# Transform and expert kernel: the loads of the next batch's input move from SyncE's queue to ScalarE's

## The diff under test

The helper that issues the five loads of one half's input now takes the queue as an argument. SyncE still issues the loads of batch 0; all later ones are issued by ScalarE. ScalarE issues half 1 of batch b+1 after the last copy of half 0 of batch b, and half 0 of batch b+2 after the last copy of half 1 of batch b, each time behind a wait on `x_used`; half 0 of batch 1 is issued ahead of the first body. SyncE's loop holds the eight weight pieces alone. ScalarE's loop covers one batch less, and its last two batches are written out behind it.

```diff
+            def load(queue, h, batch):
+                src = batch.rearrange("(j p) m -> p j m", p=P)
+                for a in range(3):
+                    group = a if h == 0 else 2 - a
+                    b = 0
+                    while b < 8:
+                        j = (8 * a + 3 * b) % J
+                        n = min(8 - b, (J - 1 - j) // 3 + 1)
+                        at = (group * 8 + b) * P
+                        queue.dma_start(xin[h][:, at:at + n * P].rearrange("p (b m) -> p b m", m=P),
+                                        src[:, j:j + 3 * (n - 1) + 1:3, h * P:(h + 1) * P]).then_inc(x_loaded[h], 16)
+                        b += n
...
-                load(0, x[0, :, :])
+                load(sp, 0, x[0, :, :])
...
-                load(1, x[0, :, :])
+                load(sp, 1, x[0, :, :])
...
                 def batch_loads(b):
-                    for h in range(2):
-                        split_pieces(b, (4 * h,), False)
-
-                        sp.wait_ge(x_used[h], b + 1)
-                        following = x[b + 1:b + 2, :, :] if isinstance(b, int) else x[bass.ds(b + 1, 1), :, :]
-                        load(h, following.rearrange("o n m -> (o n) m"))
-                        split_pieces(b, range(4 * h + 1, 4 * h + 4), False)
+                    split_pieces(b, range(8), False)
...
-                def body(b, first, last):
+                def load_ahead(h, b):
+
+                    act.wait_ge(x_used[h], b)
+                    following = x[b:b + 1, :, :] if isinstance(b, int) else x[bass.ds(b, 1), :, :]
+                    load(act, h, following.rearrange("o n m -> (o n) m"))
+
+                def body(b, first, last, more):
...
                         nc.scalar.activation(vt[h][:, VCOLS - 1:VCOLS], midbank[:, 256 + h:257 + h], ACT.Copy).then_inc(mid_v_evacuated, 1)
+                        if h == 0 and not last:
+                            load_ahead(1, b + 1)
+                        if h == 1 and more:
+                            load_ahead(0, b + 2)
...
-                body(0, True, False)
-                with act.Fori(1, B - 1) as b:
-                    body(b, False, False)
-                body(B - 1, False, True)
+                load_ahead(0, 1)
+                body(0, True, False, True)
+                with act.Fori(1, B - 2) as b:
+                    body(b, False, False, True)
+                body(B - 2, False, False, False)
+                body(B - 1, False, True, False)
```

More of the change, by code:

```diff
@@ L374, in gate_columns @@
                                      src.rearrange("p (c n) -> p c n", n=E)).then_inc(wg_stored, 16)
[L376 to L388, removed]
                 sp.dma_start(ident[:], ident_in).then_inc(const_in, 16)
```

## The computation

```python
X = np.fft.fft(x, axis=1); X = np.fft.fft(X, axis=2); X = X.real       # x: (8, 3072, 256)
x = X.reshape(8 * 3072, 256)
for layer in (1, 2):
    # layer 1 normalises x and the expert embeddings and divides by tau; layer 2 uses x @ w_gate
    probs = softmax(logits); e = argmax(logits, axis=1)
    out = probs[e] * (np.maximum(x @ w1[e], 0) @ w2[e])                # w1: 256 x 1024, w2: 1024 x 256
    x = out
```

## The kernel as it stood

| | us |
|---|---|
| median of 3 runs | 2904.26 |
| lowest and highest of the runs | 2899.26, 2907.20 |
| span of the profiled execution | 2900.7 |
| VectorE busy in the span | 1317.6 (45%) |
| ScalarE busy in the span | 1168.6 (40%) |
| TensorE matmuls busy in the span | 2682.5 (92%) |
| GpSimd busy in the span | 628.6 (22%) |

### Profiler output for the unedited kernel

The page is one execution under the profiler, slowest core; times in us unless marked ns, Lnnn a source line. Parts: engine busy times, 40 slices in busy tenths (PEclk is TensorE's granted clock), DMA queues, the critical chain, the costliest instruction groups (busy, mean ns, idle before and its releaser), DMA issues. The chain is left out here.

```text
span 2900.7 us, 64470 instructions
## 1 busy us (share of the span) xinstructions
PE 2682.5 (92%) x22938; PEld 2432.5 (84%) x22938; DVE 1317.6 (45%) x3980; ACT 1168.6 (40%) x2543; POOL 628.6 (22%) x639
## 2 busy tenths in 40 slices
PE   6777776499999999999999979999999999999998
PEld 5676675499899999999999968999999999999997
DVE  8888876144444444444444433333232323333332
ACT  3554455144443444444444423333343333333332
POOL 2445554211111111111111111111111111111111
PEclk9887897799999999999999989999999999999999
DMA  9567773426454536363545232254241523254220
GB/s 287 161 166 202 203 208 123 138 88 212 128 188 159 179 114 224 100 202 90 201 137 188 70 123 70 67 199 137 94 174 43 202 66 116 67 199 155 81 97 28
DMA packets 250174, 412.26 MB, mean 142 GB/s; under 512 B 41354, under 2 KB 192671, under 8 KB 236704
## 3 DMA queue, kind: packets, MB, share of 16 engines
q1 hardware_dynamic: 221568, 332.60, 36.8%
q0 software_dynamic: 28320, 75.94, 7.6%
HBM read 776.27 MB, written 133.29 MB: 314 GB/s over the span
## 5 line engine op out<-in xcount | busy, mean ns | idle before, releaser
L1139 DVE SCALAR_TENSOR_TENSOR m_hT_low<-m_hbank,m_hT_high 128x512 bf16<-128x512 f32 (+1 forms) x824 | 554.0, 673 | 1387.0 <-ACT m_hT_high L1252 1387.0
L1321 PE MATMUL m_hbank<-m_xT_low,up_high 128*128 128x256 bf16 (+1 forms) x3296 | 755.8, 272 | 0.0
L1323 PE MATMUL m_hbank<-m_xT_top,up_low 128*128 128x256 bf16 (+1 forms) x3296 | 746.0, 270 | 0.0
L1341 PE MATMUL m_ybank<-down_high,m_hT_low 128*128 128x264 bf16 (+1 forms) x3184 | 732.7, 278 | 0.0
L1343 PE MATMUL m_ybank<-down_low,m_hT_high 128*128 128x264 bf16 (+1 forms) x3184 | 728.8, 272 | 0.0
L1252 ACT ACTIVATE m_hT_high<-m_hbank 128x512 fp32r<-128x512 f32 (+1 forms) x824 | 480.2, 583 | 575.9 <-PE m_hbank L1323 575.7
L1318 PE MATMUL m_hbank<-m_xT_high,up_high 128*128 128x256 f32 (+1 forms) x3296 | 588.8, 301 | 6.0 <-DVE m_xT_low L1127 6.0
L1284 ACT ACTIVATE m_yr<-m_ybank,m_meta 128x264 f32<-128x264 f32 (+1 forms) x398 | 169.0, 474 | 778.7 <-PE m_ybank L1343 778.7
L1318 PEld LDWEIGHTS m_hbank<-m_xT_high,up_high 128*128 128x128 f32 x3296 | 443.2, 190 | 17.6 <-DVE m_xT_low L1127 7.2
L1338 PE MATMUL m_ybank<-down_high,m_hT_high 128*128 128x264 f32 (+1 forms) x3184 | 432.5, 288 | 1.0 <-issue 1.0
L1112 POOL DMA_INDIRECT records<-m_yr,m_idx x199 | 193.5, 972 | 1003.3 <-DVE m_idx L1197 915.6
(11 more groups left out here) (194 smaller groups left out, 2202.1 us busy)
## 6 DMA issues: line engine op xcount, KB each, us to landing
up_high<-w_high SPq DMA_DIRECT2D x210, 1024.0 KB, 6.4
down_high<-w_high SPq DMA_DIRECT2D x103, 1056.0 KB
up_low<-w_low SPq DMA_DIRECT2D x210, 512.0 KB, 8.3
down_high<-w_high SPq DMA_DIRECT2D x104, 1024.0 KB, 5.6
down_low<-w_low SPq DMA_DIRECT2D x103, 528.0 KB
down_low<-w_low SPq DMA_DIRECT2D x104, 512.0 KB, 7.0
m_xt<-records SPq DMA_DIRECT2D x192, 258.0 KB, 3.1
m_raw<-in_weights SPq DMA_DIRECT2D x66, 249.0 KB, 3.0
```

The source lines that it names most:

```text
L1139: nc.vector.scalar_tensor_tensor(hT_low[:, j % 2, 2 * i:2 * i + 2, 0:w], hbank[i][:].rearrange("p (c t) -> p c t", c=2)[:, :, 0:w], 0.0, h ...
L1321: nc.tensor.matmul(h, top_half(up_high[:, j % 2, at:at + P]), xT_low[:, c, 0:w], start=False, stop=False, skip_group_check=True)
L1323: done = nc.tensor.matmul(h, up_low[:, j % 2, at:at + P], xT_top[:, c, 0:w], start=False, stop=(c == 1), skip_group_check=True)
L1341: nc.tensor.matmul(y, hT_low[:, j % 2, c, rows], top_half(down_high[:, j % 2, cols]), start=False, stop=False, skip_group_check=True)
```

## On the chip

Change in run time: +0.64%.

| kernel | median us | lowest, highest | runs |
|---|---|---|---|
| before | 2902.74 | 2899.26, 2907.20 | 4 |
| after | 2920.13 | 2917.30, 2927.22 | 4 |

The ratio is 1.0064, with a 95% interval of 1.0048 to 1.0080: slower by 17.4 us. The profiled execution's span went from 2900.7 to 2915.5 us, and VectorE's last butterfly sum over the input, near the end of the part that the change touches, comes 17 us later (the last instruction that reads `xin` into `wsum` begins at 463.7 us, before at 446.7). The expert layers begin later by that.

The account below looks back on a forecast made before the run. The prediction took a GpSimd-VectorE loop to pace each transform batch, with ScalarE's delays absorbed and only earlier store landing counting: 7 x 0 to 0.5 us, say 2 us gained. It forecast 2902 us, within 2886 to 2916.

Parts of the forecast that it names:

- The loop: Transform stage: GpSimd's 24 indirect stores (about 35 us), their landing (about 5 us), then some 24 us waiting for VectorE pace each batch.
- the size of the hold: ScalarE, twice a batch: five load issues cost 3 to 6.4 us, estimated from SyncE's rows.
- this earlier passing of the pieces: SyncE's queue: 6.4 us less issue per half passes weight pieces on earlier, cutting part of ScalarE's 30.4 us of waits, off the loop.
- a gain of 2 us: Transform stage: last stores land up to 0.5 us earlier, 7 x 0 to 0.5 us, 0 to 3.5 us, say 2.
- the absorption: End of half 1: 2.4 us of ScalarE's idle time and VectorE's 5.5 us store wait cover the issues and delayed `ab` copies.
- The way to slower that the prediction named: ScalarE's issues block 6.4 us or more, `ab` and squares come too late for routing: 7 x 2 = 14 us, 2918 us; slower by over 0.3%: chance 0.23.
- The end of half 0: ScalarE: 8.9 us of idle time ahead of the next bank absorbs the delay from the issues there.
- The stores: End of each batch's indirect stores: as weight pieces' transfers end sooner, the last stores may land up to 0.5 us earlier.

## Review

### Why the prediction was wrong

The main cause of the 17 us is that ScalarE is held for about 10 us in most batches by the five load issues at the end of half 1, ahead of its copies of `ab` (the second transform's rows, which VectorE combines), for which VectorE then waits: those issues alone on ScalarE made the kernel slower by 0.69%, the issues at the end of half 0 alone made it faster by 0.26%, and the kernel before with a 9.9 us hold of ScalarE at that place and no change of the loads was slower by 1.53%.

**The loop.** The prediction said that the batch is paced by a loop of GpSimd's stores, their landing, VectorE's combination and routing, and the next destinations. The waits of the kernel before agree. After the change VectorE waits 40.5 us for `ab` and 11.7 for the landing, where it was 10.3 and 36.2.

**The first step that failed** is the size of the hold: the prediction let five issues cost ScalarE 3 to 6.4 us, an estimate from SyncE's rows. They measured 9.2 to 10.9 us in four of the six batches that issue there, 5.2 in one, and in one they were not felt. SyncE had paid 6.4 us in the batch that was read (6.0 to 7.8 in five batches), in an order in which its next weight pieces stood behind the loads in the same queue, so that it sent nothing else meanwhile. The change takes the loads out of that queue, and SyncE issues the stores and loads of pieces 1 to 3 at the very time at which ScalarE issues. With SyncE's pieces held back until ScalarE had issued, and everything else as in the change, the holds were 5.0 to 7.3 us and the loss was gone (ratio 1.0004). The prediction had booked exactly this earlier passing of the pieces as harmless, even as a gain of 2 us.

**The second step that failed** is the absorption. The prediction let ScalarE's 2.4 us of idle time and VectorE's 5.5 us wait for the stores cover the hold, 7.9 us in all, so that even 6.4 us would cost nothing. A hold of 3.95 us indeed cost nothing (ratio 1.0004, interval 0.9994 to 1.0013), but of 9.9 us only 3.6 were covered on average. The trace shows why the 5.5 us do not count in full: behind `ab` ScalarE copies `wg_high`, the high part of the gate weights, which VectorE needs ahead of the routing, and in the steady batches before the change this was ready only 1.6 to 2.7 us before VectorE came to it. So by an estimate from these rows about 2.4 + 2.1 = 4.5 us of a hold are covered there, and a hold of 6.4 us would have cost about 1.9 us a batch.

The size of the loss follows, by an estimate: the four holds of 9.2, 10.3, 10.9 and 10.5 us, less 4.5 us each, leave 4.7 + 5.8 + 6.4 + 6.0 = 22.9 us. In the trace the time from the last copy of half 1 to VectorE's use of `wg_high` grew by 23.0 us over these four batches (from about 20.8 to 25.4, 26.7, 27.2 and 26.8 us). In the batch with the 5.2 us hold `wg_high` was still ready 1.9 us early. Half 1's loads give back 0.26%, 7.5 us, which leaves 15 us against 17.4 measured. With SyncE's pieces held back, what the five holds exceed 4.5 us by adds up to 7.5 us too, and the gain balances it. Neither mistake alone makes the loss: before that gain, the measured holds with a cover of 7.9 us sum to 9.3 us, and six holds of 6.4 us with a cover of 4.5 us to 11 us. The way to slower that the prediction named was this mechanism, at 2 us a batch for 14 us; the range ended at 2916 us, below it and below the 2920 us measured.

**The end of half 0.** The prediction said that the 8.9 us idle ahead of half 1's first bank cover the issues there. Right: they held ScalarE for 3.2 to 3.7 us, in one batch 5.0, and the kernel with these alone on ScalarE gained 0.26%.

**The stores.** The prediction let the last stores land up to 0.5 us earlier. They landed later: the median time from issue to landing rose from 6.5 to 7.8 us.

The Trainium skill says in "DMA: Bandwidth & Descriptors", section "Issuing engines are not separate DMA queues", that transfers of any issuing engine run on the same 16 engines and interleave, and that issuing from several engines only saves the issuing sequencer's time, which it calls usually small beside the transfer. The first half agrees with the 10 us holds, which fell to 5.0 to 7.3 us when SyncE's pieces were held back. The second does not hold here: five issues took 10.3 us of ScalarE, where SyncE had paid 6.4 us, and the medians from issue to landing of one such load were 5.1 to 12.1 us.

What stays open: why the kernel with both sets of loads on ScalarE, half 0's at the end of the body, is 0.47% faster than before. ScalarE's waits for raw weights fall there from 30.4 to 4.8 us, and the stores land in 3.7 us in place of 6.5, now that half 0's loads no longer run beside them. The kernel with half 1's loads alone on ScalarE had the first (5.9 us) without the second (7.7 us) and gained 0.26%; whether the faster landing makes the rest no run shows. Nor does any run show what it is in the queue or the transfers that makes an issue wait.

### What to carry to other kernels

A DMA issue is not free for the engine that makes it: here, with other transfers in flight, five issues held ScalarE for up to 10.9 us, and what stood behind them in its stream was late by that time. So issue from a compute engine where its next work is not awaited, and at a time of little traffic: the same ten loads a batch, five of them moved from ahead of the copies of `ab` to the end of the body, turned +0.64% into -0.47%. When a duration is taken from one queue's rows to price the same issues on another, ask what the first queue will send in the meantime. And a wait that is to hide a delay hides it only for the first consumer: follow the delayed engine's stream to the last result that is awaited, here `wg_high`, and take the smallest time to spare.

### What was not expected of the hardware

The five issues of one half (1.5 MB) held their engine for very different times, with different transfers in flight: 3.2 us on ScalarE at the end of the body, some 7 us after GpSimd had issued the batch's last store; 3.2 to 3.7 us in most batches at the end of half 0, when the stores were just beginning; 6.4 us on SyncE in the midst of the stores; 5.0 to 7.3 us on ScalarE in the midst of the stores with SyncE's weight pieces held back; and 9.2 to 10.9 us in four batches with SyncE's pieces beside them. In the hold of 10.3 us the first two issues, of 512 and 384 KB, took 0.39 and 0.55 us, and the delay lay on the three behind them.
